# The copy of one of six turned probability tiles of each head moves from ScalarE to VectorE

## What was changed

VectorE copies tile 1 (the second) of every head from `psM` to `PT`, behind the row maximum of tile 3 and what else VectorE does at that step. ScalarE leaves that copy out, and its exponential of tile 3 waits instead for the turning of tile 1 itself, which has read the buffer `Pq` that it overwrites. Both engines count on the same semaphore `s_pt`.

```diff
             def exp_tile(g, par, t):
                 act.wait_ge(s_nm, T * g + t + 1)
+                if t == 3:
+                    act.wait_ge(s_ptt, T * g + 2)
+                if t == 3:
+                    act.wait_ge(s_ptt, T * g + 2)
                 if t == 0 and not (isinstance(g, int) and g < 2):
...
                     if t >= 2:
-                        keep_probs(g, odd, t - 2)
+                        if t != 3:
+                            keep_probs(g, odd, t - 2)
                     elif p1:
...
+            def keep_second_probs(g, par):
+                dve.wait_ge(s_ptt, T * g + 2)
+                nc.vector.tensor_copy(
+                    PT[par][:, :, P:2 * P].rearrange("p (h c) n -> p h c n", h=2),
+                    psM[:, :, 0:HALF].rearrange("p h (c n) -> p h c n", n=P)).then_inc(s_pt, 1)
+
...
                             onehot_step(j + 1, n)
                     if t >= 4 and raws:
                         copy_keys(j + 2, t - 4)
+                    if t == 3:
+                        keep_second_probs(g, odd)
```

## The program it belongs to

```python
# attention: 2 batches x 8 heads = 16 heads, 768 queries and keys, head dimension 64, 16 clusters
q_assign = np.argmax(np.einsum('bhsd,hcd->bhsc', q_n, c_n), axis=-1)   # q_n, k_n, c_n: normalised
k_assign = np.argmax(np.einsum('bhsd,hcd->bhsc', k_n, c_n), axis=-1)
mask = q_assign[:, :, :, None] == k_assign[:, :, None, :]
scores = scale * np.matmul(q, k.transpose(0, 1, 3, 2))
scores = np.where(mask, scores, -1000000000.0)
attn = np.exp(scores - np.max(scores, axis=-1, keepdims=True))
attn = attn / (np.sum(attn, axis=-1, keepdims=True) + 1e-09)
attn_out = np.matmul(attn, v)
...
# then a top-1 mixture of 8 experts (1536 tokens, 512 -> 1024 -> 512) and a dense layer (512 -> 2048 -> 512)
```

## Where the time went without the edit

| | |
|---|---|
| median of 3 runs | 748.32 us (747.68 to 748.76) |
| the profiled execution | 747.52 us, its span 745.8 us |
| TensorE busy in the span (PE) | 727.3 us, 98% |
| VectorE (DVE), ScalarE (ACT), GpSimd (POOL) | 432.9, 369.3, 134.7 us |
| 20 to 262 us (attention): PE, DVE, ACT | 236.17, 155.69, 172.97 us of 242.00 |
| granted TensorE clock, mean | 0.998 |

### One profiled run, no edit

How to read it: one execution, slowest core, us unless ns; L and a number is a source line. 1 busy time by engine, 2 the same in 40 slices (tenths; PEclk the granted TensorE clock), 3 DMA queues, 4 the chain that set the end, 5 groups by cost and what they waited for, 6 DMA issues and landing times.

```text
span 745.8 us, 11842 instructions
## 1 busy us (share of the span) xinstructions
PE 727.3 (98%) x4303; PEld 594.8 (80%) x4303; DVE 432.9 (58%) x763; ACT 369.3 (50%) x668; POOL 134.7 (18%) x131
## 2 busy tenths in 40 slices
PE   7999999999999999999999999999999999999996
PEld 6766666666666689999999999888888888888884
DVE  6765756657565668987888888962514225050320
ACT  4876677666767833677676675550222103120111
POOL 2202202022020004450000000130423214241231
PEclk9999999999999999999999999999999999999999
DMA  8674656656577228568666666410010000100001
GB/s 188 153 175 116 161 134 155 164 124 161 136 216 225 64 44 314 198 154 320 229 217 220 232 227 227 176 51 1 1 42 15 0 1 1 49 9 1 0 15 42
DMA packets 66368, 92.42 MB, mean 124 GB/s; under 512 B 34086, under 2 KB 37094, under 8 KB 66326
## 3 DMA queue, kind: packets, MB, share of 16 engines
q1 hardware_dynamic: 63862, 85.15, 38.9%
q0 software_dynamic: 2304, 6.31, 2.2%
q10 hardware_dynamic: 160, 0.39, 0.2%
HBM read 58.89 MB, written 12.60 MB: 96 GB/s over the span
## 4 chain that ended last, share of the span: by engine, by line
PE 61%; DVE 1%; issue 0%; ACT 0%; POOL 0%; DVEq 0%
PE psVD L1421 6%; PE psS L1378 6%; PE psS L1488 6%; PE psS L1487 6%; PE psS L1489 6%; PE psVD L1422 3%; PE psM L1504 3%; PE psVD L1504 3%; PE psM L1505 3%; PE psVD L1505 3%; PE psVD L1506 3%; PE psM L1506 3%; PE psS L1379 3%; PE psVD L403 1%; PE psS L1347 1%; PE psM L1321 1%
## 5 line engine op out<-in xcount | busy, mean ns | idle before, releaser
L1945 DVE TENSOR_SCALAR tmin<-psS,alpha_c 128x512 f32<-128x512 f32 x48 | 36.0, 751 | 148.2 <-PE psS L1489 147.8
L1031 DVE TENSOR_REDUCE neg_max<-psS 128x1 f32<-128x768 f32 x96 | 91.5, 954 | 47.4 <-PE psS L680 46.4
L1989 POOL TENSOR_TENSOR g_lo<-gf,g_hi 128x512 fp32r<-128x512 f32 x48 | 62.1, 1293 | 287.3 <-ACT g_hi L1674 287.1
L1674 ACT ACTIVATE g_hi<-gf 128x512 fp32r<-128x512 f32 x48 | 30.3, 632 | 162.3 <-DVE gf L1948 162.3
L858 ACT ACTIVATE PT<-psM 128x768 f32<-128x768 f32 x96 | 77.9, 812 | 61.8 <-PE psM L690 57.1
L511 DVE TENSOR_TENSOR w_lo<-w_raw,w_hi 128x1024 fp32r<-128x1024 f32 x88 | 104.7, 1217 | 2.3 <-ACT w_hi L507 2.3
L507 ACT ACTIVATE w_hi<-w_raw 128x1024 fp32r<-128x1024 f32 x88 | 90.4, 1053 | 0.9 <-DMA w_raw<-in_moe_w 0.9
L867 ACT ACTIVATE Pq<-psS,neg_max 128x768 f32<-128x768 f32 x96 | 86.1, 897 | 3.9 <-DVE neg_max L1031 3.3
L690 PEld LDWEIGHTS psM<-ident,Pq 128*128 128x128 f32 x576 | 63.4, 141 | 30.0 <-issue 16.8
L690 PE MATMUL psM<-ident,Pq 128*128 128x128 f32 x576 | 81.0, 277 | 5.2 <-ACT PT L858 5.0
L1488 PE MATMUL psS<-y_lo,w_hi 128*128 128x512 f32 x188 | 74.4, 396 | 0.0
(11 more groups left out here) (285 smaller groups left out, 1365.5 us busy)
## 6 DMA issues: line engine op xcount, KB each, us to landing
w_raw<-in_moe_w SPq DMA_DIRECT2D x18, 2048.0 KB
xs_slots<-zero SPq DMA_DIRECT2D x8, 768.0 KB, 5.5
K<-Kh SPq DMA_DIRECT2D x30, 192.0 KB, 2.8
w_raw<-in_moe_w_in SPq DMA_DIRECT2D x2, 2048.0 KB, 7.6
w_raw<-in_moe_w_out SPq DMA_DIRECT2D x2, 2048.0 KB, 10.8
Q<-Qh SPq DMA_DIRECT2D x16, 192.0 KB, 2.6
Q<-Qh SPq DMA_DIRECT2D x32, 96.0 KB, 2.4
Q<-Ql SPq DMA_DIRECT2D x16, 192.0 KB, 3.3
```

The source lines that it names most:

```text
L1031: nc.vector.tensor_reduce(neg_max[:, t:t + 1], psS[:, b:b + 2, 0:HALF], AX.XY, ALU.max, negate=True).then_inc(s_nm, 1)
```

## Forecast, written ahead of the run

The prediction took TensorE to bound the attention, with ScalarE and VectorE feeding it in lockstep. Seven even heads at +2.4 us and the other nine at -0.3 us made about +2.1 us net, 750.4 us, range 748.4 to 753.2 us.

## On the chip

Run time stayed within half a per cent, up by 0.27%.

The changed kernel took 750.75 us, median of 13 runs (748.49 to 752.48), against 748.62 us (747.68 to 750.81) for the kernel before, timed beside it. The ratio is 1.0027, 95% interval [1.0017, 1.0037], that is 1.3 to 2.8 us slower.

The account below looks back on a forecast made before the run.

Parts of the forecast that it names:

- The copy is on TensorE's path: Attention, even heads: TensorE stands idle 0.29 us for the copy of tile 1 before the transposes of tile 2.
- In even heads VectorE takes the copy late, behind two one-hot steps; 0.52 us: Even heads: the copy starts only at 145.15, after the second one-hot step, and ends near 146.11 instead of 145.59.
- The copy's own length, 0.96 us: Every head: VectorE's copy takes 0.96 us, like its row maximum over the same 128x768 of PSUM, against ScalarE's 0.81 us.
- The strongest counter-case: VectorE's copy takes only ScalarE's 0.81 us, which gives back 0.15 us in sixteen heads, 2.4 us; time 748.0 us.
- ScalarE's exponential of tile 3, no longer queued behind the copy, gives back 0.18 us a head: Nearly all heads: the exponential ends about 0.7 us earlier, so score tile 5's weight load loses its 0.18 us wait.
- Odd heads come out slightly ahead: Odd heads: VectorE is idle 2.32 us, so the copy starts on time; 0.15 us lost against 0.18 us gained.
- Seven even heads with the same loss, +0.34 us each: Seven even heads with one-hot steps: 0.52 us lost less 0.18 us gained, +2.4 us together.
- +2.1 us from +2.4 and -0.3: Whole kernel: seven even heads with one-hot steps add 2.4 us, the other nine heads give back 0.3 us.

## Looking back

### Why the prediction was right, and where its sum was not

The cause of the loss is that VectorE isn't free when the copy becomes ready. In five even heads the copy stands behind two steps of VectorE's work for the next pair (the one-hot steps of its clusters), which costs 0.2 us in each; and in the very first head VectorE has no gap at all, so that the copy pushes back everything behind it, which costs 0.85 us once. In the profiles the attention, measured from its first exponential to the first transpose of the experts' rows, took 291.58 us before and 292.89 and 292.92 us after the change. With the copy ahead of the one-hot steps it took 291.66 us, with the first head's 0.85 us still in it, and the kernel took the time of the one before (ratio 1.0001, interval 0.9992 to 1.0010, where the change had 1.0027 and 1.0021). With the first head's copy put back on ScalarE as well it took 290.68 us.

- **The copy is on TensorE's path,** because TensorE can't transpose ("turn") the probabilities of tile 2 until the copy of tile 1 has emptied the buffer. Right. In even heads TensorE stood 0.29 us for ScalarE's copy before the change, and 0.70 us for VectorE's after it.
- **In even heads VectorE takes the copy late, behind two one-hot steps; 0.52 us.** The mechanism is right, the term a little too large: the copy ended 2.14 us after the start of the turning of tile 1 instead of 1.72, 0.42 us later. The sum had let the copy start at the end of the one-hot step; it starts 0.09 us before that end (145.99 against 145.52 + 0.56). The Trainium skill, PSUM — Partial Sum Buffer, "Engine vs sequencer instructions", has VectorE's queue as strict first in, first out; the trace agrees, the copy could have started at 145.7 us and stood behind the step until 145.99.
- **The copy's own length, 0.96 us, by the row maximum over the same elements.** Right: 0.955 us on average, against 0.81 on ScalarE. The strongest counter-case, that VectorE would need only ScalarE's 0.81 us, did not come about.
- **ScalarE's exponential of tile 3, no longer queued behind the copy, gives back 0.18 us a head** to the scores of tile 5, which wait for it. Right: from the turning of tile 2 to score tile 5 it now takes 0.60 us where it took 0.79. Made to wait for VectorE's copy (with the copy ahead of the one-hot steps), it put 6.1 us on the attention, 0.38 us a head, and the kernel took 755.05 us; half of that is this gain, the other half the later start behind another engine's copy.
- **Odd heads come out slightly ahead.** Right: the loop's odd heads take about 0.05 us less, against a sum of -0.03.
- **Seven even heads with the same loss, +0.34 us each.** This is the step that failed. Only five of them behave so, at +0.20 to +0.23 us. In the last of the seven, in the next-to-last pair, the one-hot steps end 0.1 us before the turning of tile 1 does; TensorE waits 0.44 us, and the head takes 0.08 us less than before. And in the very first head VectorE has no gap between its steps: TensorE waited 1.34 us there, and the next head's first exponential came 0.85 us later. That is nearly as much as the five together (1.06 us), and the prediction had read a head in the middle of the loop only. In the first head the order does not matter: with the copy ahead of the one-hot steps TensorE's wait for it fell to 0.27 us, and the next head was as late. With the first head's copy left on ScalarE the attention was 0.9 us shorter and the kernel took 748.53 us (ratio to before 1.0007, interval 0.9996 to 1.0018).

The terms as they were: +0.85 for the first head, +1.06 for the five, about -0.6 for the ten others, +1.3 us in all. The prediction had +2.1 us from +2.4 and -0.3, and the timed difference was 2.1 and 1.7 us in the two measurements, with intervals from 0.9 to 2.8 us. So the nearness of 750.4 to the measured 750.75 us is in part luck. The sum was 0.8 us too high for the attention: the first head costs 0.5 us more than its share in the sum, and the six other even heads with one-hot steps and the nine heads without them cost 1.4 us less. And the timed difference holds 0.4 to 0.8 us more than the attention shows.

Where those last 0.4 to 0.8 us come from stays open; 1.3 us lies inside both intervals, at the low end of the first, so that noise isn't ruled out. Behind the attention, a load of expert weights came 2.13 us late in one execution of the changed kernel, after which TensorE stood 1.72 us and the granted clock was 0.79 on average over 8 us; that execution was 3.4 us longer behind the attention. In another execution of the same kernel the load came in time and nothing was lost. Putting matmuls without use into the kernel before, so that its experts started 1.58 us later, cost 1.5 to 3.2 us, and there, too, a load came 2.06 us late. Whether a later start makes late weights more frequent would take many more profiles than these.

### What to carry to other kernels

When work is moved to an engine with more idle time on average, look up what that engine is doing at the moment when the work becomes ready: here the place in its order, behind or ahead of two steps of 0.56 us, decided whether the loop's pairs lost 0.16 us each or gained 0.10. Read the first and the last pass of a loop as well as the middle: an engine with slack in the middle can be the pace of the first pass, and one pass can weigh nearly as much as five: here 0.85 us against 1.06. And a change in the order can pay at a place other than the moved work: here what came earlier was the exponential that had queued behind it.

### What the runs showed of the hardware

- VectorE copied 128x768 float32 elements out of PSUM in 0.955 us, and converted as many from SBUF to SBUF in 0.54 to 0.55 us in the same profile. The Trainium skill, VectorE: DVE Perf Modes, "Why PSUM operands drop a tier", says that a PSUM operand holds a float32 copy at the base rate; the trace agrees, at a factor of 1.7, with a cast and not a copy on the side of SBUF.
- Handing the exponential's start from one engine to another cost 0.19 us more than leaving it on one: ScalarE's exponential started 0.10 us before the end of a copy of its own, and 0.09 us after the end of VectorE's. With 0.15 us for the longer copy this made the 0.34 us by which the exponential came later than in the kernel before.
